# Attention, expert routing and MLP on one core: item 1 taken out of the item loops, with banks, row buffers and issue order of its own

**Profiler page.** How to read it: one execution, slowest core, us unless ns; L and a number is a source line. 1 busy time by engine, 2 the same in 40 slices (tenths; PEclk the granted TensorE clock), 3 DMA queues, 4 the chain that set the end, 5 groups by cost and what they waited for, 6 DMA issues and landing times.

```text
span 1066.7 us, 18515 instructions
## 1 busy us (share of the span) xinstructions
PE 1031.3 (97%) x5928; PEld 875.1 (82%) x5929; DVE 697.1 (65%) x1530; ACT 471.3 (44%) x945; POOL 743.5 (70%) x634
## 2 busy tenths in 40 slices
PE   7999999999986899999999999999999999999997
PEld 5777777777765788888888888999999999999995
DVE  7888888888874122322333227987877777778775
ACT  6877778777761122222222233434343333333432
POOL 5665757667515948876999505888878787787785
PEclk9999999999997999999999999999999999999999
DMA  5555665655614735453665511010100100100000
GB/s 133 131 133 145 174 154 132 177 146 134 174 46 170 270 123 180 140 197 128 199 217 204 197 48 42 1 31 20 37 4 30 31 10 21 30 30 1 11 21 29
DMA packets 98183, 109.42 MB, mean 103 GB/s; under 512 B 62592, under 2 KB 62592, under 8 KB 97600
## 3 DMA queue, kind: packets, MB, share of 16 engines
q1 hardware_dynamic: 86880, 85.40, 27.5%
q10 hardware_dynamic: 8112, 12.88, 3.6%
q0 software_dynamic: 3120, 10.24, 2.5%
HBM read 67.42 MB, written 27.32 MB: 89 GB/s over the span
## 4 chain that ended last, share of the span: by engine, by line
PE 92%; DVE 2%; POOL 2%; issue 1%; DMA 1%; ACT 1%; POOLq 0%; ACTq 0%; DVEq 0%
PE ps L1156 19%; PE ps L1171 18%; PE ps L1137 13%; PE ps L1115 11%; PE ps L912 8%; PE ps L976 7%; PE ps L951 6%; PE ps L1005 2%; PE ps L1125 2%; PE ps L887 2%; POOL x_sorted L795 2%; PE ps L962 1%; PE ps L1099 1%; PE ps L1147 1%; DMA pT_a<-in_q_dram 0%
## 5 line engine op out<-in xcount | busy, mean ns | idle before, releaser
L834 POOL TENSOR_SCALAR x_sb<-h_sq 128x384 f32<-128x384 f32 x96 | 148.5, 1547 | 8.1
L1137 PE MATMUL ps<-ring,hT 128*128 x600 | 144.8, 398 | 3.7 <-DVE hT L1468 3.6
L1115 PE MATMUL ps<-ring,xT 128*128 x600 | 142.8, 394 | 0.8 <-DVE xT L1468 0.8
L647 POOL TENSOR_TENSOR ring<-x_sb,ring 128x2048 fp32r<-128x2048 f32 x30 | 138.0, 4601 | 2.5
L1137 PEld LDWEIGHTS ps<-ring,hT 128*128 128x128 f32 x600 | 112.0, 190 | 26.8 <-issue 4.2
L1115 PEld LDWEIGHTS ps<-ring,xT 128*128 128x128 f32 x600 | 111.1, 189 | 22.8 <-issue 1.0
L831 POOL TENSOR_SCALAR poly<-h_sq 128x384 f32<-128x384 f32 x96 | 58.1, 605 | 100.6 <-ACT h_sq L1760 93.4
L1232 DVE TENSOR_REDUCE neg_max<-ps 128x1 f32<-128x576 f32 x144 | 107.1, 753 | 25.0 <-PE ps L912 24.0
L1246 DVE SCALAR_TENSOR_TENSOR probs<-ps,thresh,probs 128x576 f32<-128x576 f32 x144 | 115.7, 812 | 4.0 <-ACT probs L1603 0.5
L912 PE MATMUL ps<-k_hl,q_dup 128*128 128x288 f32 (+1 forms) x640 | 116.1, 312 | 2.1 <-DVE probs L1246 1.6
L833 POOL TENSOR_TENSOR poly<-poly,h_sq 128x384 f32<-128x384 f32 x96 | 104.3, 1087 | 8.0
(11 more groups left out here) (188 smaller groups left out, 1784.0 us busy)
## 6 DMA issues: line engine op xcount, KB each, us to landing
x_sb<-in_moe_w_dram SPq DMA_DIRECT2D x26, 1024.0 KB, 6.1
q_dup<-q_dup SPq DMA_DIRECT2D x30, 288.0 KB, 3.1
y_ranked<-y_sb ACTq DMA_DIRECT2D x25, 256.5 KB, 3.2
x_sorted<-y_sb SPq DMA_DIRECT2D x12, 514.0 KB, 4.3
xs<-x_sorted ACTq DMA_DIRECT2D x22, 257.0 KB, 2.8
k_hl<-k_low SPq DMA_DIRECT2D x30, 160.0 KB, 2.5
v_in<-in_v_dram SPq DMA_DIRECT2D x32, 128.0 KB, 2.5
raw_early<-in_moe_w_dram SPq DMA_DIRECT2D x16, 256.0 KB, 3.2
```

Source lines behind the costliest of these rows:

```text
L647: pool.tensor_tensor(ring[:, low:low + CHUNK], raw, ring[:, high:high + CHUNK].bitcast(F32), ALU.subtract).then_inc(w_ready, 1)
L834: pool.tensor_scalar(is_large[:, b, :], h_sq[:, b, :], T_SQ, None, ALU.is_ge).then_inc(large_ready, 1)
L1115: mm = pe.matmul(psS[:, 0, n, :], xT[:, px, c * P:(c + 1) * P], ring[:, bass.ds(lo + (pw * SLOT + c * F + n * 512), 512)], start=(c == 0 a ...
L1137: mm = pe.matmul(psO[:, 0, :], hT[:, px, c * P:(c + 1) * P], ring[:, bass.ds(lo + (pw * SLOT + DC * F + c * DM), DM)], start=(c == 0 and p ...
```

**Old kernel.**

- time, median of 3: 1068.58 us
- profiled execution, its own time / span: 1068.46 us / 1066.7 us
- mean granted clock of TensorE: 0.989
- busy PE / PEld / DVE / ACT / POOL: 97% / 82% / 65% / 44% / 70%
- chain that ended last: PE / DVE / POOL / issue / DMA / ACT: 92 / 2 / 2 / 1 / 1 / 1%
- up of the items (L1115), 600 matmuls: 142.8 us
- down of the items (L1137), 600 matmuls: 144.8 us

**Task.**

```python
# 1. attention: q, k, v are (4, 8, 576, 64) -> x is (2304, 512)
x = attention_with_threshold(q, k, v, tau)
# 2. experts: w1 (8, 512, 1024), w2 (8, 1024, 512)
logits = x @ w_gate
expert_idx = np.argmax(logits, axis=1)
gate_w = probs[np.arange(N), expert_idx]
for e in range(E):
    mask = expert_idx == e
    h = np.maximum(x[mask] @ w1[e], 0.0)
    out[mask] = gate_w[mask, None] * (h @ w2[e])
# 3. MLP: h = out @ w_in (512, 2048); g = h - np.tanh(h); result = g @ w_out
```

**Modification.** The first `up` and the hidden transposes of item 0 are cut into halves and interleaved with item 1. Item 1 gets its own operand buffer `xT_next`, its own transposing bank (`psT[:, 1]`) and its own result bank (`psO[:, 1]`). Item 3 is read into a second row buffer (`xs_third`) and its transposes stand inside `down(1)`, after 5 of its 8 chunks; item 4 is read into `xs_in` at once behind it. On ScalarE `high_hT(1)` moves ahead of the wait for the scatter, and `relu(2)` ahead of `store_rows(0)`. On VectorE `low_hT(1)` moves ahead of `copy_y(0)`, and in every item that is read from `x_sorted` the low part is made ahead of the copy to `meta`, which gets a semaphore of its own (`meta_kept`). All three loops begin at item 2.

```diff
...
+        def xT_of(t):
+            return (psT[:, 1, :], xT_next) if t is NEXT else (psT[:, 0, :], xT)
+        def y_bank(t):
+            return psO[:, 1, :] if t is NEXT else psO[:, 0, :]
...
             def turn_rows(t, picked=None):
                 if picked is None:
-                    pe.wait_ge(xs_landed, 16 * (t - PICKED + 1))
+                    pe.wait_ge(xs_landed, 16 * (t - PICKED))
+                elif t is PICKED:
+                    pe.wait_ge(third_landed, 16)
...
+            def down(t, first=False, between=None):
+                e, lo = expert_of(t)
                 pe.wait_ge(w_ready, (e + 1) * CHUNKS)
                 if not first:
                     pe.wait_ge(y_ready, t)
                 pe.wait_ge(hT_ready, 2 * t + 2)
+                place = y_bank(t)
                 for c in range(FC):
+                    if between is not None and c == ROWS_AT:
+                        turn_rows(between, xs_third)
...
-            up(0, first=True)
-            turn_rows(1, first_rows[1])
-            turn_hidden(0)
-            up(1)
+            e, lo = expert_of(0)
+            pe.wait_ge(w_ready, e * CHUNKS + CHUNKS // 2)
+            pe.wait_ge(xT_high, 1)
+            up_half(0, 0, lo, first=True)
+            turn_rows(NEXT, first_rows[NEXT])
+            up_half(0, 1, lo)
+            e, lo = expert_of(NEXT)
+            hidden_half(0, 0)
+            pe.wait_ge(w_ready, e * CHUNKS + CHUNKS // 2)
+            pe.wait_ge(xT_ready, NEXT + 1)
+            up_half(NEXT, 0, lo)
+            hidden_half(0, 1)
+            up_half(NEXT, 1, lo)
             turn_rows(2, first_rows[2])
             down(0, first=True)
-            with pe.Fori(1, ITEMS - 2) as t:
+            turn_hidden(NEXT)
+            up(2)
+            down(NEXT, first=True, between=3)
+            with pe.Fori(2, ITEMS - 2) as t:
                 turn_hidden(t)
                 up(t + 1)
                 turn_rows(t + 2)
...
             def low_xT(t, picked=False):
                 dve.wait_ge(xT_high, t + 1)
+                place, rows_in = xT_of(t)
+                low_of(rows_in[:, 1, :], place, rows_in[:, 0, :]).then_inc(xT_ready, 1)
                 if not picked:
-                    dve.tensor_copy(meta[:, bass.ds(t, 1), :].rearrange("p o x -> p (o x)"), xs_in[:, GATE:TOKEN + 1])
-                low_of(xT[:, 1, :], psT[:, 0, :], xT[:, 0, :]).then_inc(xT_ready, 1)
+                    rows = xs_third if t is PICKED else xs_in
+                    dve.tensor_copy(meta[:, bass.ds(t, 1), :].rearrange("p o x -> p (o x)"), rows[:, GATE:TOKEN + 1]
+                                    ).then_inc(meta_kept, 1)
...
             low_hT(0)
             low_xT(2, picked=True)
+            low_hT(NEXT)
             copy_y(0, first=True)
-            with dve.Fori(1, ITEMS - 2) as t:
+            low_xT(3)
+            copy_y(NEXT)
+            with dve.Fori(2, ITEMS - 2) as t:
...
+            def load_third():
+                act.wait_ge(xs_trans, 2)
+                act.dma_start(xs_third[:, :], x_sorted[PICKED * P:(PICKED + 1) * P, :]).then_inc(third_landed, 16)
+
+            def load_rows(t, first=False):
+                if first:
+                    act.wait_ge(xs_trans, 1)
+                else:
+                    act.wait_ge(xs_trans, t)
+                    act.wait_ge(meta_kept, t - PICKED)
...
             high_xT(0)
-            relu(0)
-            high_xT(1)
+            relu(0, (0,))
+            high_xT(NEXT)
+            relu(0, (1,))
             high_hT(0)
             relu(1)
             high_xT(2)
+            high_hT(NEXT)
             act.wait_ge(x_scattered, 16 * TILES)
-            load_rows(3)
+            load_third()
+            load_rows(4, first=True)
+            relu(2)
             store_rows(0)
-            with act.Fori(1, ITEMS - 3) as t:
+            high_xT(3)
+            store_rows(NEXT)
+            with act.Fori(2, ITEMS - 3) as t:
                 high_hT(t)
                 relu(t + 1)
                 high_xT(t + 2)
...
```

More of the change, by code:

```diff
@@ L42, in attention_moe_mlp @@
     FFC = FF // P
+    ROWS_AT = 5
     GT = 3
@@ L168, in attention_moe_mlp @@
         sb("xs2_rest", [P, P])
-        xs_in = xs2[:, 0, :]
+        xs_in, xs_third = xs2[:, 0, :], xs2[:, 1, :]
         (_, probs, pT_a, pT_b, oT_a, oT_b, back_w, v_in, lg_parts, q_in, k_in, ends_in, q_raw, k_raw, k_low,
@@ L215, in attention_moe_mlp @@
         raw_late = x_sb[:, :, :].rearrange("p t d -> p (t d)")[:, 0:CHUNKS * CHUNK].rearrange("p (b n) -> p b n", b=CHUNKS)
-        xT, _, h_sb, hT = at_once([("xT", [P, 2, DM], F32R), ("x2T_rest", [P, 2 * DC * GW - 2 * DM], F32), ("h_sb", [P, F], F32), ("hT", [P, 2, F], F32R)])
+        xT, xT_next, _, h_sb, hT = at_once([("xT", [P, 2, DM], F32R), ("xT_next", [P, 2, DM], F32R),
+                                            ("x2T_rest", [P, 2 * DC * GW - 4 * DM], F32), ("h_sb", [P, F], F32),
+                                            ("hT", [P, 2, F], F32R)])
         x2T_even = sb("x2T_even", [P, 2, DC, GW], F32R)
@@ L307, in attention_moe_mlp @@
         xs_landed = sem("xs_landed")
+        third_landed = sem("third_landed")
+        meta_kept = sem("meta_kept")
         xs_trans = sem("xs_trans")
@@ L425, in hid @@
             return ps[:, b % 4, 0:GW]
+        NEXT = 1
+        def xT_of(t):
+            return (psT[:, 1, :], xT_next) if t is NEXT else (psT[:, 0, :], xT)
+        def y_bank(t):
+            return psO[:, 1, :] if t is NEXT else psO[:, 0, :]
         FIRST_TURNS = (4, 5, 7)
@@ L615, in _ @@
                 if e == E - 1 and q == CHUNKS - 1:
-                    sp.wait_ge(xs_trans, PICKED)
+                    sp.wait_ge(xs_trans, PICKED + 1)
+                    sp.wait_ge(meta_kept, 1)
                     sp.wait_ge(y_stored, 16 * stored_for(0))
@@ L1097, in turn_rows, with expert_of @@
                 rows = xs_in if picked is None else picked
+                place, _ = xT_of(t)
                 for c in range(DC):
-                    mm = pe.transpose(psT[:, 0, c * P:(c + 1) * P], rows[:, c * P:(c + 1) * P], ident[:, :])
+                    mm = pe.transpose(place[:, c * P:(c + 1) * P], rows[:, c * P:(c + 1) * P], ident[:, :])
                 mm.then_inc(xs_trans, 1)
-            def up(t, first=False):
+            def expert_of(t):
                 e = pe.value_load(item_e_i[0:1, bass.ds(t, 1)], min_val=0, max_val=E - 1)
-                lo = pe.snap((e % 2) * (2 * SLOT))
+                return e, pe.snap((e % 2) * (2 * SLOT))
@@ new lines, in up_half @@
+            def up_half(t, n, lo, first=False):
+                _, rows_in = xT_of(t)
+                for px, pw in PASSES:
+                    if first and px == 1:
+                        pe.wait_ge(xT_ready, t + 1)
+                    for c in range(DC):
+                        mm = pe.matmul(psS[:, 0, n, :], rows_in[:, px, c * P:(c + 1) * P],
+                                       ring[:, bass.ds(lo + (pw * SLOT + c * F + n * 512), 512)],
+                                       start=(c == 0 and px + pw == 0), stop=(c == DC - 1 and px == 1))
+                mm.then_inc(h_psum, 1)
@@ L1105, in up @@
+            def up(t):
+                e, lo = expert_of(t)
                 pe.wait_ge(w_ready, e * CHUNKS + CHUNKS // 2)
[L1106 to L1109, removed]
+                pe.wait_ge(xT_ready, t + 1)
                 for n in range(F // 512):
[L1111 to L1118, removed]
+                    up_half(t, n, lo)
@@ L1120, in turn_hidden, with hidden_half @@
+            def hidden_half(t, n):
+                pe.wait_ge(h_ready, 2 * t + n + 1)
+                for c in range(4):
+                    f = n * 512 + c * P
+                    mm = pe.transpose(psS[:, 1, n, c * P:(c + 1) * P], h_sb[:, f:f + P], ident[:, :])
+                mm.then_inc(hT_psum, 1)
             def turn_hidden(t):
                 for n in range(F // 512):
[L1122 to L1130, removed]
+                    hidden_half(t, n)
+            def down(t, first=False, between=None):
+                e, lo = expert_of(t)
                 pe.wait_ge(w_ready, (e + 1) * CHUNKS)
@@ L1134, in down @@
                 pe.wait_ge(hT_ready, 2 * t + 2)
+                place = y_bank(t)
                 for c in range(FC):
+                    if between is not None and c == ROWS_AT:
+                        turn_rows(between, xs_third)
                     for px, pw in PASSES:
-                        mm = pe.matmul(psO[:, 0, :], hT[:, px, c * P:(c + 1) * P],
+                        mm = pe.matmul(place, hT[:, px, c * P:(c + 1) * P],
                                        ring[:, bass.ds(lo + (pw * SLOT + DC * F + c * DM), DM)],
@@ L1491, in copy_y @@
                 dve.wait_ge(items_done, t + 2)
-                dve.tensor_scalar(y_sb[:, 0:DM], psO[:, 0, :], of_item(t, 0), None, ALU.mult).then_inc(y_ready, 1)
```

(16 more changed lines are left out.)

**After the run.** New time over old: 0.9944, so faster.

The kernel after took 1062.38 us (median of 6 runs, 1061.35 to 1062.76) against 1068.48 us for the kernel before in the same session (median of 6, 1067.98 to 1069.16). The ratio is 0.9944 with a 95% interval of 0.9933 to 0.9955, so it is faster by 6.1 us, between 4.8 and 7.2 us by the interval.

A forecast was written before the change was run, and what follows sets the result against it. TensorE, running without gaps outside 335 to about 380 us, was taken as the bound, so gains there reach the end: 6.5 - 1.4, about 5.1 us, giving 1063.5 us, with 1061.8 to 1066.0 holding 8 times in 10.

The forecast's parts named there:

- The two waits and the clock: TensorE at the items' start: waits of 0.81 and 3.59 us and 1.63 us of slow clock go, 6.0 us together.
- The halves of item 0: Start of the items on TensorE: cutting item 0 into halves hides some 0.3 to 0.6 us more of turn-round.
- The new wait at down(2): TensorE before down(2): item 2's hidden parts, behind item 0's store, come at 373.8 or later; 1.0 to 1.8 us given back.
- The way to the other side: Inside down(1): item 3's read comes as late as 370, 6 us wait and slow clock, about 1070 us; chance of slower 0.04.
- Low part ahead of the meta copy: VectorE, items read from x_sorted: the order of low part and meta copy is off the path in the steady loop.

**Why the prediction was right, and where it was off.**

**The main cause.** The gain comes from the order of issue on ScalarE and VectorE: item 1's high and low hidden parts no longer stand behind the end of the scatter and the store of item 0. With that order alone undone, and all banks, buffers and halves kept, the kernel took 1068.78 us and lost everything; with that order alone made in the kernel before, it took 1064.14 us, 4.2 of the 6.1 us. The prediction named this wait and this reason.

**The two waits and the clock: right.** I summed 0.81 us for item 1's low part, 3.59 us ahead of down(1), the second product of item 1, and 1.63 us of slow clock in it. In the trace all three are gone. Between the start of down(0) and that of up(3), the first product of item 3, the kernel before took 24.12 us (373.41 - 349.29) and the kernel after 18.63 (367.30 - 348.67). These 5.49 us and the 0.62 us by which down(0) starts earlier give the 6.11 us that the trace shows at up(3). That the clock followed the wait is shown by the runs. Where TensorE had been idle for 3.59 us (the kernel before) and 4.05 us (the order alone undone), the granted clock of the 10 us window was 0.83 and 0.69; where it had been idle for 1.70 and 2.69 us (down(1) made to wait for item 0's result again) it stayed at 1.00. The DMA share was 1.01 to 1.03 in all four. The Trainium skill, "TensorE: Matmul & The Clock Gate", Part 1, says that the lower of the clock's two levels, 1.2 and 2.4 GHz, is the default and that activity releases the engine from it; these rows agree.

**The halves of item 0: near the forecast, and partly lost to the clock.** I took the whole 0.81 us wait and added 0.3 to 0.6 us of hidden turn-round, 1.1 to 1.4 us together. down(0) started only 0.62 us earlier. Part of the difference is the clock of these two executions at the start of the items: by windows of 1 us it was back at full speed at about 335.8 us in the kernel before and at about 336.4 us in the kernel after (0.61 in the window from 335 us and 0.79 in the one from 336 us). Between two executions at full clock throughout, one with the halves undone alone and one that differs from the kernel after only behind down(0), the stretch from up(0) to down(0) was 1.07 us shorter with the halves (12.80 against 13.87). So the wait was sized right and the turn-round, 0.27 us, was a little less than its lower bound.

**The new wait at down(2): the term that was wrong.** I gave back 1.0 to 1.8 us, because item 1's result waits for item 0's store to leave the one row buffer of results, and item 2's hidden parts stand behind it. The chain is real but ended 0.6 us before TensorE came (372.58 against 373.21); with the 0.3 us that pass between the end of such a low part and TensorE's start, it was clear of binding by 0.3 us. Three small errors made the difference. The store landed at 369.14, where I had kept the 370.1 of the kernel before and expected the early read of item 4 to delay it further: it was issued 0.5 us sooner (362.09 instead of 362.62) and took 0.4 us less. Of these 0.5 us, 0.2 come from gates that landed sooner (361.11 instead of 361.34); the rest has no known cause, as ScalarE had no work in hand ahead of the store in either kernel. From the landing to the end of the low part it took 3.4 us, not 3.7. And TensorE arrived at 373.2, not 372.8. So the sum was 5.1 us instead of the measured 6.1. The forecast time was 1.1 us too long (1063.5 against 1062.38) because of this term: without it the sum was 6.5 us, 0.4 above the measured gain. The chain can bind: with the meta copy put ahead of the low part again, and the store landing at 369.61 in that execution, down(2) started 0.24 us late.

**The own result bank: not priced, and it counts.** I treated the bank as part of removing the wait. With only the wait for item 0's result put back, the kernel took 1064.88 us, so in the finished kernel the bank is worth 2.5 us. In the traces 1.9 us of that lie between down(0) and up(3) and 0.9 us before down(2), where a copy of VectorE was held up by GpSimd, less 0.3 us by which that execution was ahead at the start. The parts of the change don't add up one by one: that kernel, with the halves and the second row buffer, was no faster than the kernel before with the new order alone (1064.14 us), as with one bank down(1) began 1.09 us after the gates had landed in both. And with the order undone the bank brought nothing.

**The way to the other side did not occur.** I gave a small chance to the read of item 3 coming in late, with a 6 us wait in the middle of down(1). Its rows were read at 357.86 and turned at 363.99 in the middle of down(1) without a wait, though the DMA engines were full (1.02). The second row buffer and this place of the transposes were not undone by themselves, so what they are worth alone is not shown; all parts beside the order together are worth 1.8 us.

**Low part ahead of the meta copy.** I called it off the path in the steady loop. TensorE has no wait there in either kernel. At the start, putting the old order back gave 1063.03 us, too near to 1062.38 to tell, and its profiled execution has no wait for item 3's rows; this stays open.

**What to carry to other kernels.**

When an engine waits in the middle of a start-up, look at what stands ahead of the needed instruction in its producer's queue, before adding buffers: here moving two operations (item 1's high and low hidden parts) ahead of waits for DMA brought two thirds of the gain, and the new bank was worth something only after it. Price a long idle time of TensorE with the clock it costs afterwards, and a short one without (here 3.59 and 4.05 us cost it, 2.69 us did not). Before giving back part of a gain to a chain that hangs on a store, work out anew when the store is issued and lands; here a margin of 0.3 us decided whether it cost anything. And before comparing a stretch between two traces, look at the granted clock in it: it made 0.5 us out of 1.07.

**What the hardware showed that I had not expected.**

**A copy of two columns that lasts 4.58 us.** VectorE's copy of 128x2 f32 from SBUF to SBUF took 0.157 us at the least, and wherever it took over 0.25 us, in all seven kernels that have it, it ended 0.01 to 0.04 us after a GpSimd instruction: 4.58 us beside a subtraction of 4.58 us with the wait for item 0's result put back, and 3.76 us in the kernel after. With the order alone changed it outlasted one GpSimd instruction and ended with the next (2.70 us from 364.29; those end at 365.08 and 366.97). Copies of 128x1 took 0.14 to 0.16 us, beside the same subtractions too, and splitting the wide one in two removed the effect in all 22 items. The Trainium skill, "SBUF — State Buffer", section "SBUF: two separate sides", says that VectorE in a 2-port mode and GpSimd take the shared ports as an exclusive lock for a whole instruction. The Trainium skill's "VectorE: DVE Perf Modes", section "Mode 2×_2P — use both read ports for one tensor", lets a copy within SBUF use such a mode where its outermost dimension longer than one is even, or odd and the same on both sides. Both agree with the rows: two columns have such a dimension, one column has none. No run tried three columns.

**The clock's loss differs from run to run for like waits.** After 3.59 us idle the 24 matmuls lost 1.6 us; after 4.05 us idle the first 15 alone lost 2.8 us. Windows of 1 us show why: in the kernel before the granted clock fell only after matmuls had started again and was at 0.50 to 0.75 in four windows (366 to 370 us), with the order undone it fell before they started and was at 0.50 in six windows (364 to 370 us) and at 0.70 in the next. At the start of the items, two kernels with the same TensorE code up to down(1) had 0.70 and 0.95 of the clock from 330 to 340 us, and reached down(0) at 348.37 and 347.72. A part worth half a microsecond was therefore read from distances inside the trace at the same clock, not from the times.
